# First group of an attention and two-FFN kernel: input product in float32 with unsplit weights, two DMA transposes done by TensorE

### What does this kernel compute?

```python
x = attention(q, k, v)               # 4 batches, 8 heads, 576 tokens, 64 per head; block-causal, blocks of 64
x = x.transpose(0, 2, 1, 3).reshape(2304, 512)
h = x @ w_in                         # 512 -> 1024
solu = h * softmax(h)
ln = (solu - mean(solu)) / sqrt(var(solu) + 1e-6) * g_ln
x = ln @ w_out                       # 1024 -> 512
h = x @ w_in2                        # 512 -> 2048
g = h * tanh(softplus(h))            # Mish
out = g @ w_out2                     # 2048 -> 512
```

### What was edited?

Four things, all in the first group of 256 tokens (r < 0) and the first attention unit (u = 0):

- `solu_in` of the first group multiplies in float32: the sums of attention are copied once to a float32 tile `xT` (new step `x_copy`, scaled by 16) and multiplied by the raw weight pieces 0 to 3, two matmuls of 128x512 per step. The four steps of two tiles make 16 float32 matmuls in place of 48 float16 ones. The halves of these four pieces are first needed by the second group, and their split now stands after that of pieces 4 to 9 in the plan; the loading buffers are dealt out anew for it.
- The first unit's scaled probabilities are transposed by TensorE in float32 (`flip`, 8 transposes) and split out of PSUM into `pT`.
- The first group's normalised rows are transposed by TensorE in float32 (`flip_ln`, 16 transposes) and split out of PSUM into `lnT`.
- The table of times is new for all steps, and the `warm` steps hold 140 transposes in place of 210.

```diff
-SPLIT_BY_ACT_DVE = tuple(range(20))
+SPLIT_BY_ACT_DVE = (4, 5, 6, 7, 8, 9, 0, 1, 2, 3) + tuple(range(10, 20))
-ROOMS = ((0, 5, 10), (1, 6, 11), (2, 7, 12), (3, 8, 13), (16,), (17,), (20, 22), (21, 23), (4, 9, 18), (14, 19), (15,))
+ROOMS = ((0, 10), (1, 11), (2, 12), (3, 13), (16,), (17,), (20, 22), (21, 23), (4, 7, 18), (5, 8, 15, 19), (6, 9, 14))
+FLIPPED = 1
-WARM = (22, 10, 18, 72, 17, 7, 10, 31, 14, 9,)
+WARM = (22, 18, 18, 27, 5, 15, 16, 8, 11,)
...
+        def ln_flip_of(t, h):
+            return banks[:, LN_FLIP_BANK[t][h]].rearrange("r (c n) -> r c n", n=P)
+        def lnT_of(t, h, part):
+            return lnT[:, h, part, :, P * t:P * (t + 1)]
...
+            def flip(u, i):
+                pe.wait_ge(scaled, SCALED[u] + i + 1)
+                pe.wait_ge(prob_padded, min(u, 1) + 1)
+                wait(pe, p_lo_done, HALVINGS[u - 1] + i + 1 if u else 0)
+                for s in range(4):
+                    at = 512 * i + P * s
+                    mm = pe.transpose(flip_of(i)[:, P * s:P * (s + 1)], prob[:, u % 2, at:at + P], ident[:])
+                mm.then_inc(flipped, 1)
+            def flip_ln(r, t, h):
+                pe.wait_ge(ln_done, ln_count(r, t, h))
+                if t and h:
+                    pe.wait_ge(ln_lo, ln_count(r, 0, h))
+                for c in range(4):
+                    at = 512 * h + P * c
+                    mm = pe.transpose(ln_flip_of(t, h)[:, c], solu[:, t, at:at + P], ident[:])
+                mm.then_inc(ln_flipped, 1)
...
             def solu_in(r, t, half, j):
...
-                if r < 0 and t == 0:
-                    if half == 0 and j == 0:
-                        pe.wait_ge(exp_done, EXPS[2])
-                    pe.wait_ge((w_hi_done, w_lo_done)[j], w_parts(2 * half + 1))
+                if r == 0 and t == 0 and j == 0:
+                    pe.wait_ge(w_lo_done, w_parts(2 * half + 1))
+                if r < 0:
+                    if half == 0:
+                        pe.wait_ge(x_done, 1 + t * (1 + j))
+                        if t == 0 and j == 0:
+                            pe.wait_ge(exp_done, EXPS[2])
+                        elif j == 0:
+                            pe.wait_ge(p_lo_done, HALVINGS[FLIPPED])
+                    if t == 0:
+                        pe.wait_ge(w_in[room_of(2 * half + j)[0]], 16)
+                    for c in (2 * j, 2 * j + 1):
+                        mm = pe.matmul(h1_of(t)[:, half], xT[:, c, P * t:P * (t + 1)],
+                                       raw_of(2 * half + j)[:, 512 * (c % 2):512 * (c % 2 + 1)],
+                                       start=(c == 0), stop=(c == DMC - 1))
+                    if half and j:
+                        mm.then_inc(h1_done, 1)
+                    return
...
             def solu_out(r, c, part, t):
                 if r < 0 and c == 0:
-                    pe.wait_ge(ln_turned[part], 16 * (t + 1))
+                    pe.wait_ge(ln_lo, ln_count(r, t, part))
...
             def low(u, k):
+                if u < FLIPPED:
+                    dve.tensor_tensor(pT_of(u, 1, i), flips_of(u, i), pT_of(u, 0, i), ALU.subtract).then_inc(p_lo_done, 1)
+                    return
...
             def ln_low(r, t, h):
+                if r < 0:
+                    dve.tensor_tensor(lnT_of(t, h, 1), ln_flip_of(t, h), lnT_of(t, h, 0), ALU.subtract).then_inc(ln_lo, 1)
+                    return
...
+            def x_copy(a, s):
+                act.wait_ge(pv_done, first_of(a) + s + 1)
+                act.activation(xT[:, x_pairs(a, s), x_cols(a)], x_sums(a, s), ACT.Copy, scale=S_W).then_inc(x_done, 1)
...
             def ln_high(r, t, h):
+                if r < 0:
+                    act.wait_ge(ln_flipped, ln_count(r, t, h))
+                    act.activation(lnT_of(t, h, 0), ln_flip_of(t, h), ACT.Copy).then_inc(ln_hi, 1)
+                    return
```

More of the change, by code:

```diff
@@ L111, in at_once, with turns_until @@
 def at_once(u):
-    return place(u)[1] == 0
+    return u < FLIPPED or place(u)[1] == 0
+def turns_until(u):
+    return (u - FLIPPED + 2) // 2 if u >= FLIPPED else 0
 def halvings_of(u):
@@ L129 @@
 SCALED = before([2 * at_once(u) for u in range(UNITS)])
-PADDED = [u for a in range(5 * BATCH) for u in range(first_of(a), first_of(a + 1))[:2]]
+PADDED = [u for a in range(1, 5 * BATCH) for u in range(first_of(a), first_of(a + 1))[:2]]
 def x_parts(a):
@@ L150, in ln_count, with ln_turns @@
     return 2 * t + h + 1 if r < 0 else 2 * TPG + TPG * r + t + 1
+def ln_turns(r, t):
+    return TPG * r + t + 1
 def q_parts(a):
@@ L179, in s_place, with p_place @@
     return 512 * i + j * width(blocks_of(place(u)[1])[i])
+def p_place(u, i, j=0):
+    return 512 * i + j * padded(u) if u < FLIPPED else s_place(u, i, j)
 def row_half(u, i, h):
@@ L192, in o_before @@
     return a - 1
-X_BEFORE = before([x_parts(a) for a in range(5 * BATCH)])
+X_BEFORE = before([x_parts(a) if a >= TPG else 0 for a in range(5 * BATCH)])
+FIRST_X = [(a, s) for a in range(TPG) for s in range(x_parts(a))]
 N_MI = F2C // 2
@@ L210 @@
 SCALINGS = [(u, i) for u in N_ALL if at_once(u) for i in range(2)]
-X_PARTS = [(a, s) for a in N_TILES for s in range(x_parts(a))]
+X_PARTS = [(a, s) for a in N_TILES[TPG:] for s in range(x_parts(a))]
 LN_PARTS = [(r, t, h) for r, t in TILES_OF_GROUPS for h in ln_parts(r)]
-WARM = (22, 10, 18, 72, 17, 7, 10, 31, 14, 9,)
+FLIPS = [(u, i) for u in range(FLIPPED) for i in range(2)]
+WARM = (22, 18, 18, 27, 5, 15, 16, 8, 11,)
 STEPS = {
@@ L227 @@
     "low": HALVINGS_OF_UNITS,
-    "turn": [(u,) for u in N_ALL],
+    "flip": FLIPS,
+    "turn": [(u,) for u in N_ALL if u >= FLIPPED],
     "value": [(u,) for u in N_ALL],
+    "x_copy": FIRST_X,
     "x_high": X_PARTS,
@@ L260 @@
     "ln_low": LN_PARTS,
-    "turn_ln": LN_PARTS,
+    "flip_ln": [of for of in LN_PARTS if of[0] < 0],
+    "turn_ln": [of for of in LN_PARTS if of[0] >= 0],
     "solu_out": [(r, c, part, t) for r in ROUNDS for t in ((0, 1) if r < 0 else (2,)) for part in range(2) for c in range(DMC)],
@@ L301 @@
[L301 to L305, removed]
[7 rows of a table removed]
-        "low": (1610, 1643, 2031, 2063, 2096, 2135, 2823, 2856, 2888, 2927, 3651, 3697, 3941, 3987, 4784, 4936,
[7 rows of a table removed]
@@ L332 @@
-        42349, 44411, 45761, 49944, 53289, 56701, 60621),
-        "load_q": (598, 886, 2610, 4775, 7241, 9904, 12810, 13630, 14615, 19465, 21524, 27868, 27916, 33522, 34175,
-        41432, 42770, 44473),
-        "q_first": (490,),
-        "q_high": (556, 1472, 3481, 4444, 8400, 12236, 12503, 13888, 14151, 21383, 26144, 26359, 33263, 33315,
-        39693, 42236, 43727, 46221, 47209),
-        "q_low": (734, 1930, 4638, 7159, 8520, 12435, 13404, 14095, 19009, 21449, 26504, 26777, 33426, 33486, 41092,
@@ L339 @@
-        42696, 43793, 46982, 47336),
-        "k_high": (490, 1864, 2276, 2809, 4133),
+        "warm": (150, 761, 1163, 1452, 1860, 4027, 4281, 5108, 5431),
+        "score": (562, 693, 995, 2135, 2718, 3171, 3976, 4705, 5649, 6472, 7127, 9235, 9722, 11260, 12221, 12563,
[3 rows of a table added]
+        "max": (684, 889, 1088, 2387, 2921, 3342, 4292, 5044, 5800, 6571, 7318, 9388, 9905, 11619, 12314, 12652,
[3 rows of a table added]
+        "exp": (729, 758, 786, 815, 844, 879, 913, 947, 1406, 1445, 1485, 1530, 1623, 1785, 1824, 1928, 2439, 2489,
[9 rows of a table added]
@@ new lines @@
+        "invert": (995, 1771, 2474, 3048, 3216, 4730, 5913, 6305, 7558, 8057, 9219, 9971, 10068, 12052, 12745,
[3 rows of a table added]
+        "scale": (1055, 1326, 13261, 13294, 27215, 27248, 43514, 43547),
+        "pad": (141, 156, 2704, 3237, 5712, 6723, 10104, 10887, 12940, 13519, 13989, 14989, 16010, 20259, 20459,
+        22190, 22724, 26807, 27242, 28506, 33671, 34018, 36108, 36308, 41566, 41767, 43591, 43785, 45565, 48559,
+        48820, 50809, 52883, 56180, 56589),
+        "high": (1184, 1575, 1973, 2043, 2078, 2118, 2545, 2579, 2614, 2654, 3148, 3193, 3474, 3519, 4945, 4990,
[7 rows of a table added]
@@ new lines @@
+        "low": (1651, 1711, 2113, 2145, 2178, 2217, 2606, 2678, 2711, 2750, 3244, 3290, 3634, 3793, 5217, 5263,
[7 rows of a table added]
+        "flip": (1110, 1398),
+        "turn": (2270, 2803, 3356, 3860, 5330, 6206, 6765, 7898, 9538, 9739, 10331, 10913, 12590, 13169, 13555,
[3 rows of a table added]
+        "value": (1792, 2778, 3244, 3844, 4333, 6412, 7737, 9447, 9515, 10193, 10261, 11343, 11388, 13119, 13654,
[3 rows of a table added]
+        "x_copy": (1880, 2865, 3447),
+        "x_high": (8296, 10349, 13899, 14924, 17577, 21078, 24502, 27858, 28811, 35287, 38815, 42461, 46066, 46331,
@@ new lines @@
+        49338, 53821, 58534, 60866),
+        "x_low": (8358, 10410, 13939, 14985, 17654, 21140, 24563, 27898, 28873, 35348, 38969, 42946, 46106, 46392,
+        49399, 54071, 58608, 60906),
+        "load_q": (565, 997, 2471, 4558, 7572, 8558, 12761, 12953, 14319, 19574, 22491, 27364, 27661, 34493, 36123,
+        41738, 43558, 45528),
+        "q_first": (490,),
```

(182 more changed lines are left out.)

29 lines of the change are left out of this document (removed), and 166 rows, old and new, of the table TIMES.

### What does the profiler show before the change?

The page is one execution under the profiler, slowest core; times in us unless marked ns, Lnnn a source line. Parts: engine busy times, 40 slices in busy tenths (PEclk is TensorE's granted clock), DMA queues, the critical chain, the costliest instruction groups (busy, mean ns, idle before and its releaser), DMA issues.

```text
span 694.1 us, 15539 instructions
## 1 busy us (share of the span) xinstructions
PE 681.4 (98%) x6546; PEld 463.6 (67%) x6546; DVE 386.1 (56%) x795; ACT 381.9 (55%) x809; POOL 56.7 (8%) x78
## 2 busy tenths in 40 slices
PE   8989999999999999999999999999999999999998
PEld 7658854687447855785478547874687558845873
DVE  7998968763777248323853487638452852251110
ACT  7986963575566455254746564646475643442231
POOL 0000074310000002300000000410000000000000
PEclk9999999999999999999999999999999999999999
DMA  9999855861277207800672048521640393003000
GB/s 329 205 226 254 220 124 122 176 150 32 43 133 169 46 1 112 179 16 1 113 138 55 1 78 178 90 71 32 124 68 24 62 174 55 1 7 71 16 1 30
DMA packets 157430, 68.12 MB, mean 98 GB/s; under 512 B 143792, under 2 KB 146352, under 8 KB 157360
## 3 DMA queue, kind: packets, MB, share of 16 engines
q1 hardware_dynamic: 157360, 67.13, 45.1%
HBM read 26.74 MB, written 4.72 MB: 45 GB/s over the span
## 4 chain that ended last, share of the span: by engine, by line
PE 87%; DVE 7%; DMA 3%; ACT 2%; issue 1%; SPq 0%; DVEq 0%; ACTq 0%
PE banks L882 27%; PE banks L901 26%; PE banks L864 13%; PE banks L846 11%; PE banks L817 4%; PE banks L787 4%; DMA pT<-halves 1%; PE banks L774 1%; DVE halves L1016 1%; DVE WL L1034 1%; DMA w_raw<-w 1%; DMA lnT<-ln_split 1%; DVE nmax L990 1%; ACT prob L1184 1%; DVE stat L1046 0%
## 5 line engine op out<-in xcount | busy, mean ns | idle before, releaser
L882 PE MATMUL banks<-x2T_hi,WH 128*128 128x256 f16 x576 | 157.1, 273 | 0.5 <-DVE x2T_lo L1092 0.3
L882 PE MATMUL banks<-x2T_lo,WH 128*128 128x256 f16 x576 | 157.0, 273 | 0.0
L882 PE MATMUL banks<-x2T_hi,WL 128*128 128x256 f16 x576 | 157.0, 273 | 0.0
L901 PE MATMUL banks<-WH,gT_hi 128*128 128x512 f16 x288 | 109.4, 380 | 0.3 <-DVE stat L1057 0.3
L901 PE MATMUL banks<-WH,gT_lo 128*128 128x512 f16 x288 | 109.2, 379 | 0.0
L901 PE MATMUL banks<-WL,gT_hi 128*128 128x512 f16 x288 | 109.2, 379 | 0.0
L1101 DVE SCALAR_TENSOR_TENSOR gT_lo<-gbuf,gT_hi 128x512 f16<-128x512 f32 x72 | 49.7, 701 | 104.4 <-ACT gT_hi L1269 104.4
L1184 ACT ACTIVATE prob<-banks,nmax 128x64 f32<-128x64 f32 (+8 forms) x144 | 74.4, 527 | 52.1 <-DVE nmax L990 46.7
L864 PE MATMUL banks<-lnT,WH 128*128 128x256 f16 (+1 forms) x640 | 97.9, 265 | 2.3 <-DMA lnT<-ln_split 2.3
L1262 ACT ACTIVATE gbuf<-banks 128x512 f32<-128x512 f32 x72 | 42.9, 595 | 95.2 <-PE banks L882 93.9
L1198 ACT ACTIVATE halves<-prob,rinv 128x320 f16<-128x320 f32 (+4 forms) x112 | 64.9, 608 | 35.2 <-DVE rinv L999 28.4
(11 more groups left out here) (98 smaller groups left out, 984.8 us busy)
## 6 DMA issues: line engine op xcount, KB each, us to landing
w_raw<-w SPq DMA_DIRECT2D x12, 512.0 KB, 5.5
out<-osb SPq DMA_DIRECT2D x18, 256.0 KB, 2.9
q_raw<-q SPq DMA_DIRECT2D x16, 256.0 KB, 4.0
k_raw<-k SPq DMA_DIRECT2D x12, 288.0 KB, 3.8
own_raw<-w SPq DMA_DIRECT2D x6, 512.0 KB, 6.1
v_raw<-va SPq DMA_DIRECT2D x12, 256.0 KB, 2.9
ln_raw<-w SPq DMA_DIRECT2D x4, 512.0 KB, 4.5
solu<-w SPq DMA_DIRECT2D x2, 512.0 KB, 7.5
```

Of the source, the lines that this page charges most:

```text
L882: mm = pe.matmul(banks[:, MI_BANK[n % 2], G * j:G * (j + 1)], w2i(b, c, m), (x2T_hi, x2T_lo)[a][:, c], start=(c == 0 and i == 0), stop=(c ...
L901: mm = pe.matmul(banks[:, MO_BANK[i]], (gT_hi, gT_lo)[a][:, m, P * i:P * (i + 1)], w2o(b, m), start=(m == 0 and term == 0), stop=(m == F2C ...
```

### How long did it take before?

| of the kernel before | value |
|---|---|
| median of three runs | 694.18 us |
| the profiled execution, timed | 695.9 us |
| span of the profiled execution | 694.1 us |
| TensorE (PE) busy | 681.4 us, 98% |
| VectorE (DVE) busy | 386.1 us, 56% |
| ScalarE (ACT) busy | 381.9 us, 55% |
| GpSimd (POOL) busy | 56.7 us, 8% |
| PE busy from 150 us to the end, of 544.10 us | 539.93 us |
| `warm` steps: PE matmuls up to 80 us, line 908 | 210, 26.8 us busy |
| PE idle before its first wait on `lnT`, line 864 | 2.3 us |

### What was expected?

TensorE was taken as nearly always busy from about 70 us, so the start counted: 7.8 + 4 - 2.7 - 3.9 = 5.2 us, cut to 1.4 us for VectorE's put-off splits, giving 692.8 us, range 689.5 to 696.5.

### Did it help?

Run time stayed within half a per cent, up by 0.34%.

The changed kernel takes 696.31 us (median of five runs, 695.06 to 698.14), the kernel before 694.18 us. The ratio is 1.0034, 95% interval 1.0018 to 1.005: slower by a third of a per cent. Ten more runs of it beside 30 of the kernel before, on one chip, gave 695.43 us against 693.73 us, ratio 1.0022 (1.0005 to 1.0039).

What follows compares the result with a forecast made beforehand.

Steps and rivals of the forecast that it cites:

- the 5.2 us that TensorE was to gain: TensorE's start, up to about 70 us: 7.8 + 4 - 2.7 - 3.9 = 5.2 us gained by TensorE alone.
- the slow side that was named: Between 80 and 120 us late splits starve Mish and the second group, TensorE waits for VectorE: 696.5 us; slower 0.28.
- The removed DMA wait gives 2.25 us and the slow clock 1.8 us: At the DMA transpose of the first normalised rows: removing wait (2.25 us) and slow stretch (1.8 us) gives about 4 us.
- 70 fillers are worth 7.8 us: TensorE's start: 70 fillers left out, 0.112 us each, save 7.8 us if nothing else opens a gap.
- The float32 product costs up to 3.9 us more: First group's SoLU input product: 16 float32 matmuls replace 48 float16 ones (10.4 us), costing -3.2 to +3.9 us; upper end taken.
- 24 transposes cost 2.7 us: TensorE's start: 24 added float32 transposes at 0.112 us each cost 2.7 us.
- The put-off splits land at 80 to 90 us, where VectorE is full, and give back most of the gain: VectorE at 80 to 90 us (busy 9.78 of 10): put-off splits land there, leaving 1.4 us of the gain.

### Why was the prediction wrong?

The forecast was 692.8 us, faster; the kernel became slower, 696.31 us against 694.18 us. The main cause: the first Mish product (the first matmul of `x @ w_in2`), from which on TensorE hardly stops, starts no earlier, at 67.4 and 67.8 us in two traces of the changed kernel against 67.5 us reckoned for a run of the kernel before at full clock. So the 5.2 us that TensorE was to gain ahead of it were not gained. And TensorE has 1.4 us more work behind it (623.1 us against 621.7 us), because one score step and one value step of attention, 1.39 us, now come after it and not before it. That accounts for 1.4 of the 1.7 to 2.1 us by which the medians differ. The cut is read from traces; no run puts the two steps back, so it was not tried whether an order exists that has both. That 696.31 us lies close to the 696.5 us of the slow side that was named is luck: it was reached another way.

Why the start did not move: up to it VectorE has the least room, and TensorE's busy time there holds 140 fillers. VectorE is busy 60.6 of 67.4 us, and the splits that were meant to leave this stretch stayed in it. From the maximum of the first tile (for its softmax) to the last normalised rows VectorE has 9.5 us of weight splits, not 2.8, and the stretch is 7.4 us longer. So the float32 product brings the maximum of the first tile 2.8 us earlier (29.3 us, not 32.1), and the last rows leave VectorE 4.7 us later (62.5 us, not 57.8). Before, the DMA followed then, with a median of 4.0 us from issue to landing; the changed kernel saves that, and the two cancel. In the trace of the old order with 140 fillers, at full clock there, the last DMA of these rows lands at 63.04 us, against 62.5 us at which VectorE hands over the last rows in the changed kernel. ScalarE has split 16 weight pieces by the start, not 12. This part is a reading of traces that the runs bear out in parts: with the product in one pass of bfloat16, 11 us less work for TensorE at full clock, the start stayed at 67.65 us and the time at 695.33 us; with VectorE spared 4 us of low halves the start came 0.9 to 1.3 us earlier; with four of VectorE's splits moved behind the rows it came at 70.74 us, because the exponentials then waited. In these runs no single engine sets the start; which waits hold it is argued, not shown.

The steps of the prediction, one by one:

- *The removed DMA wait gives 2.25 us and the slow clock 1.8 us.* The wait went, from 2.25 to 0.42 us, but it was the first tile's; the second tile's rows decide, and they were no earlier. The slow clock belonged to the traced execution: 23 of 30 other runs of the kernel before ran at a mean clock of 0.999 or 1.0. Neither was there to be had in full.
- *70 fillers are worth 7.8 us.* This is the step that failed most: the sum took fillers as time on the path. With 70 fillers cut and nothing else, the kernel before took 695.42 us against 693.73 us, 1.7 us more. Fillers stand in gaps that other engines make, and its first Mish product started at 67.79 us, no earlier.
- *The float32 product costs up to 3.9 us more.* The size was right: 14.5 us in place of 10.4 us. (The Trainium skill, FP8 and Floating Point Precision, TensorE Precision Notes, gives true FP32 four passes through the array; the trace agrees in time, 0.90 us a matmul against 0.216 us in float16, 4.2 times.) But it stands where TensorE had fillers, so it was no cost at the start: with the product in one pass of bfloat16 the start (67.65 us) and the time (695.33 us against 695.43 us) stayed.
- *24 transposes cost 2.7 us.* Their cadence was right, their place was not reckoned: they put TensorE into the chain between VectorE and ScalarE. With only the rows turned by TensorE, the kernel before was 1.5 us slower (696.0 us against 694.52 us), even with the first eight transposes placed ahead of the fillers.
- *The put-off splits land at 80 to 90 us, where VectorE is full, and give back most of the gain.* They landed ahead of 67 us. VectorE is busy 7.20 us from 80 to 90 us, less than the 9.78 us of before, and TensorE stayed full there. The code shows why they could not go so far: pieces 10 to 13 are loaded into the buffers of 0 to 3 once these are split, and Mish's outputs take the same space.

The way to the slow side that was named, Mish and the second group starved between 80 and 120 us by a VectorE too full of splits, is not what happened in the two traces of the changed kernel.

Open: five of all 15 runs of the changed kernel took 697.46 us or more, four of them at a mean clock of 0.999 or above, and no trace shows why; both traces are of runs at 695.1 us. Only with VectorE's put-off low halves left out was such a long run traced (698.42 us): TensorE waits 2.2 us for VectorE at 106 us, and then has 3.4 us at half clock.

### What carries over to other kernels?

Before an engine's time is added up as a gain, ask what it was waiting for: fillers and the busiest engine's own work are worth nothing if two others set when it can begin. To put work off helps only past the point that the path runs through; follow the buffers to see how far it can go. Cut the traces where the bottleneck engine becomes continuous, and compare the start, the work left and the waits behind; and look at the clock of many runs before a slow stretch of one trace is counted as a cost.

### What did the runs show of the hardware?

- A float32 matmul of 128x512 takes 0.90 us here, in two records of 0.45 us; in float16 0.216 us. A float32 transpose of 128x128 takes 0.112 us in a row of equal ones.
- TensorE's clock fell to half where its work was cut: from 27.9 us for 10.2 us when the float32 product became one pass, and from 19.0 us for 6.8 us when fillers were cut. The first of these did not move the start of the first Mish product (67.65 us against 67.4 and 67.8 us).
- A lead can vanish: a start 0.4 us later in one of the two traces of the changed kernel ended in nearly the same span, 693.3 us against 693.2 us, with 0.4 us less idle time behind it.
